# Hash sums in four quarters of 32 rows instead of two halves of 64, mask rows packed into 32

**Trace summary.** How to read it: one execution, slowest core, us unless ns; L and a number is a source line. 1 busy time by engine, 2 the same in 40 slices (tenths; PEclk the granted TensorE clock), 3 DMA queues, 4 the chain that set the end, 5 groups by cost and what they waited for, 6 DMA issues and landing times.

```text
span 727.4 us, 12342 instructions
## 1 busy us (share of the span) xinstructions
PE 706.6 (97%) x3924; PEld 607.5 (84%) x3924; DVE 395.0 (54%) x663; ACT 324.3 (45%) x634; POOL 406.5 (56%) x471
## 2 busy tenths in 40 slices
PE   6899999999999999999999999999999999999997
PEld 4666666666666599999999999989999999999996
DVE  4887888888787434432354444443352245444443
ACT  4678778787887421111243333331111134333332
POOL 4767878878777822524565455454351465554541
PEclk9899999999999999999999999999999999999999
DMA  7324433443332112011231111314101222111202
GB/s 230 85 85 137 118 92 98 137 117 91 98 101 100 55 44 86 22 43 51 73 88 58 58 58 58 130 50 139 72 22 43 64 58 87 58 58 63 81 15 87
DMA packets 25115, 58.33 MB, mean 80 GB/s; under 512 B 3476, under 2 KB 5524, under 8 KB 25096
## 3 DMA queue, kind: packets, MB, share of 16 engines
q1 hardware_dynamic: 23368, 54.94, 25.1%
q10 hardware_dynamic: 1728, 3.15, 1.2%
HBM read 51.43 MB, written 3.15 MB: 75 GB/s over the span
## 4 chain that ended last, share of the span: by engine, by line
PE 80%; DVE 13%; issue 4%; ACT 1%; DMA 1%; SPq 1%; DVEq 0%
PE bank L891 22%; PE bank L890 21%; PE bank L889 21%; PE bank L828 6%; PE bank L814 4%; DVE minus_max L682 4%; DVE pt L659 3%; DVE row_alone L668 3%; PE bank L845 3%; PE bank L848 2%; DVE k_mask L649 2%; PE bank L801 1%; DMA k_raw<-k_t 1%; ACT weights L507 1%; DVE row_sum_eps L674 0%
## 5 line engine op out<-in xcount | busy, mean ns | idle before, releaser
L346 POOL TENSOR_TENSOR gate_cell<-identity 1x1 f32<-1x1 f32 x151 | 29.8, 197 | 262.3 <-PE bank L891 240.4
L682 DVE TENSOR_REDUCE minus_max<-bank 128x1 f32<-128x768 f32 x96 | 91.3, 952 | 36.8 <-PE bank L848 36.3
L439 POOL TENSOR_TENSOR ring_low<-ring_raw,ring_high 128x512 fp32r<-128x512 f32 (+2 forms) x52 | 105.8, 2035 | 4.3
L507 ACT ACTIVATE weights<-bank,minus_max 128x768 f32<-128x768 f32 x96 | 86.5, 901 | 37.3 <-DVE minus_max L682 34.4
L889 PE MATMUL bank<-x_high,ring_high 128*128 x288 | 96.4, 335 | 0.0
L890 PE MATMUL bank<-x_low,ring_high 128*128 x288 | 96.3, 334 | 0.0
L891 PE MATMUL bank<-x_high,ring_low 128*128 x288 | 96.3, 334 | 0.0
L389 POOL TENSOR_SCALAR weights<-weights,row_inv,row_uniform 128x768 f32<-128x768 f32 x96 | 92.9, 973 | 0.0
L814 PE MATMUL bank<-identity,weights 128*128 128x128 f32 x576 | 84.4, 278 | 7.7 <-DVE pt L659 6.0
L891 PE MATMUL bank<-y_high,ring_low 128*128 128x384 f32 x256 | 86.8, 339 | 0.0
L890 PE MATMUL bank<-y_low,ring_high 128*128 128x384 f32 x256 | 86.7, 339 | 0.0
(11 more groups left out here) (91 smaller groups left out, 1352.2 us busy)
## 6 DMA issues: line engine op xcount, KB each, us to landing
ring_raw<-w_up SPq DMA_DIRECT2D x12, 768.0 KB, 4.4
ring_raw<-w_in SPq DMA_DIRECT2D x32, 256.0 KB, 2.7
out_raw<-w_out SPq DMA_DIRECT2D x32, 256.0 KB, 2.6
q_raw<-q_t SPq DMA_DIRECT2D x16, 384.0 KB, 5.0
k_raw<-k_t SPq DMA_DIRECT2D x16, 384.0 KB, 5.8
both_raw<-q_t SPq DMA_DIRECT2D x16, 192.0 KB, 3.2
both_raw<-k_t SPq DMA_DIRECT2D x16, 192.0 KB, 3.4
v_raw<-v_r SPq DMA_DIRECT2D x16, 192.0 KB, 2.4
```

The source lines that it names most:

```text
L439: nc.gpsimd.tensor_tensor(ring_low[n][:, 0:cols], ring_raw[n][:, 0:cols], ring_high[n][:, 0:cols].bitcast(F32), ALU.subtract).then_inc(rin ...
L507: nc.scalar.activation(weights[:, i, :].rearrange("p (j k) -> p j k", j=2), bank[:, 2 * (i % 2):2 * (i % 2) + 2, 0:HALF], ACT.Exp, bias=mi ...
L682: nc.vector.tensor_reduce(minus_max[:, s:s + 1], bank[:, 2 * (i % 2):2 * (i % 2) + 2, 0:HALF], AX.XY, ALU.max, negate=True).then_inc(max_r ...
```

**Starting point.**

- time, median of 3: 729.1 us (728.87 to 730.17)
- the profiled execution: 729.24 us, its span 727.4 us
- PE (matmul) busy: 706.6 us, 97%
- DVE busy: 395.0 us, 54%
- ACT busy: 324.3 us, 45%
- POOL busy: 406.5 us, 56%
- granted TensorE clock: 0.995 of full speed
- chain that ended last: PE 80%, DVE 13%, issue 4%, ACT 1%
- of it L801 (sum_bits), L649 (take_bits): 1%, 2%
- of it L682 (maximum), L659 (copy), L668 (statistics): 4%, 3%, 3%

**Task.**

```python
q_bits = (np.einsum('bhsd,dk->bhsk', q, proj) > 0)      # proj is 64 x 6
k_bits = (np.einsum('bhsd,dk->bhsk', k, proj) > 0)
mask = q_bucket[:, :, :, None] == k_bucket[:, :, None, :]
scores = scale * np.matmul(q, k.transpose(0, 1, 3, 2))
scores = np.where(mask, scores, -1000000000.0)
scores = scores - np.max(scores, axis=-1, keepdims=True)
attn = np.exp(scores)
attn = attn / (np.sum(attn, axis=-1, keepdims=True) + 1e-09)
...
h = np.maximum(np.maximum(x @ w1, x @ w2), x @ w3)      # x is 1536 x 512, w1 is 512 x 768
x = h @ w_out
...
h = x @ w_in                                            # w_in is 512 x 2048
g = np.where(h >= 1, h, np.where(h <= -1, 0.0, (h + 1) ** 2 / 4))
out = g @ w_out
```

**Patch.** The sums of a head come in four matmuls of 32 output rows and 192 tokens each, into the four groups of 32 PSUM partitions, where there were two of 64 rows and 384 tokens. The constant rows move from 38 to 43 to rows 20 to 25, so that all mask rows lie in the first 32. DVE takes the bits in four operations of 26 rows and 192 columns instead of two of 44 rows and 384 columns. What waits for the bits waits for four counts a head. The first head's query rows are taken with a floor and a scale by row. POOL fills k_mask with the penalty in one memset, where it made a zero fill and then a second memset; DVE sets six small constants more.

```diff
--- before.py
+++ after.py
@@ -37,7 +37,7 @@
 
 
 
-KEY_ROW, QUERY_ROW, CONST_ROW = 0, 8, 44
+KEY_ROW, QUERY_ROW, CONST_ROW = 0, 8, 26
 
 
 def pair_row(bits):
@@ -70,7 +70,9 @@
     PAIR_ROW = pair_row(BITS)
     LAG_NORM, LAG_T, LAG_PV, LAG_OUT = GROUP, TILES, 2 * TILES, 3 * TILES
     BURST = 2
-    BIT_ROWS = 64
+    BIT_ROWS = 32
+    QUARTERS = P // BIT_ROWS
+    QUARTER = S // QUARTERS
     assert S == 768 and D == 64 and HEADS == 16 and UNITS % SLOTS == 0
 
     held = []
@@ -93,6 +95,8 @@
     ring_low = [sb(f"ring_low{i}", [P, UP_COLS], F32R) for i in range(2)]
     identity = sb("identity", [P, P])
     proj_sides = sb("proj_sides", [P, BIT_ROWS])
+    first_floor = sb("first_floor", [BIT_ROWS, 1])
+    first_scale = sb("first_scale", [BIT_ROWS, 1])
     proj_pairs = sb("proj_pairs", [D, BIT_ROWS])
     bit_scale = sb("bit_scale", [P, 1])
     minus_one = sb("minus_one", [P, 1])
@@ -266,7 +270,7 @@
 
         def move_bits(h, n):
 
-            sp.wait_ge(bits_parts, 2 * h + 2)
+            sp.wait_ge(bits_parts, QUARTERS * h + QUARTERS)
             sp.dma_start(q_mask[n][PAIR_ROW:PAIR_ROW + 2 * BITS, :].bitcast(F32),
                          k_mask[n][QUERY_ROW:QUERY_ROW + 2 * BITS, :].bitcast(F32)).then_inc(bits_moved[n], 16)
 
@@ -347,13 +351,10 @@
 
 
         for n in two:
-            nc.gpsimd.memset(k_mask[n][0:D, :].bitcast(F32), 0.0)
+            nc.gpsimd.memset(k_mask[n][0:D, :].bitcast(F32), -PENALTY).then_inc(mask_zeros[n], 1)
             nc.gpsimd.memset(q_mask[n][0:D, :].bitcast(F32), 0.0).then_inc(mask_zeros[n], 1)
-            pool.wait_ge(mask_zeros[n], 1)
+            pool.wait_ge(mask_zeros[n], 2)
             nc.gpsimd.memset(q_mask[n][KEY_ROW:KEY_ROW + BITS, :].bitcast(F32), -PENALTY).then_inc(mask_zeros[n], 1)
-
-            pool.wait_ge(mask_zeros[n], 2)
-            nc.gpsimd.memset(k_mask[n][D // 2:D, :].bitcast(F32), -PENALTY).then_inc(mask_zeros[n], 1)
             pool.wait_ge(mask_zeros[n], 3)
         nc.gpsimd.memset(identity[:, :], 0.0).then_inc(pool_zeros, 1)
         pool.wait_ge(pool_zeros, 1)
@@ -619,7 +620,9 @@
     def _(dve):
         nc.vector.memset(warm[:, :], 0.0).then_inc(warm_ready, 1)
         nc.vector.memset(warm_tile[:, :].bitcast(F32), 0.0).then_inc(warm_ready, 1)
-        nc.vector.memset(bit_scale[:, :], 1.0)
+        nc.vector.memset(bit_scale[:, :], 2 * PENALTY)
+        nc.vector.memset(first_floor[:, :], 0.0)
+        nc.vector.memset(first_scale[:, :], 1.0)
         nc.vector.memset(minus_one[:, :], -1.0)
         nc.vector.memset(one_half[:, :], 0.5)
 
@@ -633,9 +636,13 @@
         nc.vector.memset(credit[:, 8:9], 0.0).then_inc(x_low_ready, 2)
         nc.vector.memset(credit[:, 5:6], 0.0).then_inc(dve_zeros, 1)
         dve.wait_ge(dve_zeros, 1)
-        nc.vector.memset(bit_scale[D // 2:D, :], 2 * PENALTY)
-        nc.vector.memset(bit_scale[D + D // 2:P, :], 2 * PENALTY).then_inc(dve_consts, 1)
+        for part in range(QUARTERS):
+            nc.vector.memset(bit_scale[part * BIT_ROWS:part * BIT_ROWS + PAIR_ROW, :], 1.0)
+        nc.vector.memset(first_scale[0:BITS, :], -PENALTY)
+        nc.vector.memset(first_floor[0:PAIR_ROW, :], 1.0).then_inc(dve_consts, 1)
         dve.wait_ge(dve_consts, 1)
+        nc.vector.memset(first_floor[0:BITS, :], -1.0).then_inc(dve_consts, 1)
+        dve.wait_ge(dve_consts, 2)
 
         dve.wait_ge(q_high, 1)
         nc.vector.tensor_tensor(q_main[0][0:D, :], q_raw[0][0:D, :], q_main[0][0:D, :].bitcast(F32),
@@ -644,9 +651,10 @@
         def take_bits(h, n):
 
             dve.wait_ge(bits_summed, h + 1)
-            for j in two:
-                rows = slice(j * BIT_ROWS, j * BIT_ROWS + CONST_ROW)
-                nc.vector.tensor_scalar(k_mask[n][0:CONST_ROW, j * HALF:(j + 1) * HALF], bank[rows, 6 + n, 0:HALF],
+            for part in range(QUARTERS):
+                rows = slice(part * BIT_ROWS, part * BIT_ROWS + CONST_ROW)
+                cols = slice(part * QUARTER, (part + 1) * QUARTER)
+                nc.vector.tensor_scalar(k_mask[n][0:CONST_ROW, cols], bank[rows, 6 + n, 0:QUARTER],
                                         0.0, bit_scale[rows, :], ALU.is_gt, ALU.mult).then_inc(bits_parts, 1)
 
         def bring_second(pair, s, begun):
@@ -701,8 +709,9 @@
                                        ALU.mult, ALU.subtract).then_inc(k_low, 1)
         take_bits(0, 0)
         dve.wait_ge(first_bits_summed, 1)
-        nc.vector.tensor_scalar(q_mask[0][D // 2:D, :].rearrange("p (j k) -> p j k", j=2),
-                                bank[D // 2:D, 2:4, 0:HALF], 0.0, 1.0, ALU.is_gt, ALU.mult).then_inc(bits_moved[0], 16)
+        nc.vector.tensor_scalar(q_mask[0][0:BIT_ROWS, :].rearrange("p (j k) -> p j k", j=2),
+                                bank[0:BIT_ROWS, 2:4, 0:HALF], first_floor[:, :], first_scale[:, :],
+                                ALU.is_gt, ALU.mult).then_inc(bits_moved[0], 16)
         dve.wait_ge(mask_zeros[1], 3)
         slots(0, 0, False)
         slots(1, 1, False)
@@ -797,9 +806,9 @@
             pe.wait_ge(both_loaded[n], 32 * index + 32)
             if begun:
                 pe.wait_ge(evicted, 2 * h - 6)
-            for j in two:
-                last = mm(bank[j * BIT_ROWS:(j + 1) * BIT_ROWS, 6 + n, 0:HALF], proj_sides[:, :],
-                          both_raw[n][:, j * HALF:(j + 1) * HALF], start=True, stop=True)
+            for part in range(QUARTERS):
+                last = mm(bank[part * BIT_ROWS:(part + 1) * BIT_ROWS, 6 + n, 0:QUARTER], proj_sides[:, :],
+                          both_raw[n][:, part * QUARTER:(part + 1) * QUARTER], start=True, stop=True)
             last.then_inc(bits_summed, 1)
 
         def transpose_half(pair, s, j, first):
@@ -837,7 +846,7 @@
             if i == 0:
                 pe.wait_ge(q_low, h + 1)
                 pe.wait_ge(k_low, h + 1)
-                pe.wait_ge(bits_parts, 2 * h + 2)
+                pe.wait_ge(bits_parts, QUARTERS * h + QUARTERS)
                 pe.wait_ge(bits_moved[n], 16 * pair + 16)
                 pe.wait_ge(high_moved[n], 16 * pair + 16)
             tile = slice(i * P, (i + 1) * P)
```

**Forecast.** The prediction took each attention head's path to run partly on TensorE, partly on DVE. From 729.1 us it took 3.8 us for shorter sums and added 1.2 us of DVE cost: 726.5 us, range 723.5 to 732.0 us.

**Outcome.** About level: a run takes 0.46% less time than it did.

The changed kernel took 726.23 us (median of 6 runs, 726.12 to 727.3), the kernel before beside it 729.11 us. The ratio is 0.9954, with a 95% interval of 0.9938 to 0.9970: 0.46% faster, 2.9 us, close to the forecast of 726.5 us. The profiled execution of the changed kernel took 727.3 us.

A forecast was written before the change was run, and what follows sets the result against it.

The forecast's parts named there:

- a balance inside the attention: Attention, first 235 us: shorter hash sums save 3.8 us, longer DVE bit taking leaves 1.2 us on the path.
- only the attention is touched: Whole kernel: the change affects just the attention, 16 heads in the first 235 us.
- The saving on TensorE: Hash sums in the attention: 0.65 us a head falls to 0.33 or 0.45 us; 0.25 us in 15 heads, 3.8 us.
- each head: Hash sums on the TensorE path: a shorter sum lets DVE's maximum begin earlier, 0.25 us saved in all 15 heads.
- The side-by-side run of the four matmuls: Hash sums on TensorE: four matmuls of 32 rows and half the columns run together in different column groups, about 0.33 us.
- the prediction's other value: Hash sums on TensorE: about 0.45 us a head if weight loads set the pace, instead of about 0.33 us.
- The cost on DVE: Bit taking in the attention: four operations of about 430 ns, 1.72 us a head for 1.22, 7.5 us in 15 heads.
- The claim that this cost is swallowed: Statistics operation after the bits: held by POOL's key cut, its hold shortens by 0.5 us; 0.08 us a head stays, 1.2 us.
- The start: Start of the kernel: no gain; DVE's longer bit taking uses up POOL's two saved memsets and the shorter sums.
- The strongest way to the other side: Attention: POOL's hold moves with DVE or is none, 7.5 us stay against 3.8 saved, 732.8 us; slower by over 0.2%: 0.30.

The follow-up runs named there:

- The last three kernels: Kernel before with y, cut g and all behind moved (730.25 us), y and out moved (727.86 us), or all dense tensors 64 bytes up (730.48 us); beside 729.97 us.

**Why the prediction was right in number and mostly wrong in its reason.**

The change cut the hash sums of the attention into four quarters. The prediction forecast 726.5 us from a balance inside the attention: shorter sums on TensorE against more DVE work that a wait would swallow. The kernel went from 729.11 to 726.23 us. The main cause is another one: the change made small tensors smaller, so that the tensors of the dense layers moved 192 bytes down in SBUF, and TensorE starts the matmuls over y (the input of the second dense layer) every 174.0 ns on average instead of every 176.8 ns, with nothing that it waits for. That is shown both ways. The kernel before, with nothing changed but the addresses, took 726.61 us (ratio 0.9955). The changed kernel with 192 unused bytes that put the addresses back took 728.62 us (ratio 0.9986, interval 0.9969 to 1.0004). In the traces both kernels take 472.7 us for the dense layers at the old addresses and 470.3 us at the new ones. These 2.4 us are most of the 2.9 us. The prediction said that only the attention is touched; that sentence is the step that failed, and that the number came out is in good part luck.

Point by point:

- The saving on TensorE was put at 0.25 us in each of 15 heads, 3.8 us. One head's sums fell from 0.65 to 0.46 us, 0.19 us, a little less. The larger error is "each head". From the sixth head on, in every second head DVE is held for 2.0 us by POOL ahead of the sums and comes late to the maximum that follows them, so that shorter sums shorten nothing. With half the tokens left out of the sums of the kernel before, which takes 0.33 us from each head's, two heads became 0.29 us shorter, not 0.66. The side-by-side run of the four matmuls did come: by the records of the changed kernel they start 6 to 7 ns apart, in two rounds of four. 0.33 us wasn't reached; 0.46 us is near the prediction's other value, 0.45 us if weight loads set the pace, but that they do is not shown. The Trainium skill, "TensorE: Matmul & The Clock Gate", section "Measured speedup vs the span model", gives a pack as one matmul's time plus some 4 ns for each further tile; the 6 to 7 ns here are a little more.
- The cost on DVE was put at four operations of 430 ns and 0.5 us more a head. They took 410 ns each and 1.73 us for 1.25 us. This was right, and better than the rows it came from: on the line through 950 ns for 768 columns and 611 ns for 384, 192 columns take 441 ns.
- The claim that this cost is swallowed was right, and better than the 0.08 us a head left for it. The statistics operation behind it went from 0.65 to 0.17 us. With 0.47 us of DVE work added to the kernel before and nothing else, two heads took 29.19 us for 29.17 us. DVE's operation, 3 columns wide, ends when POOL's cut of the keys ends (208.92 and 208.90 us; with the added work 208.68 and 208.65 us), and POOL's start is set by ACT. The Trainium skill, "SBUF — State Buffer", section "SBUF: two separate sides", says that a GpSimd operation and a DVE operation that runs in a two-port mode share one pair of ports as an exclusive lock, which whichever starts first gets for the whole instruction. The ends agree with it; that DVE's operation runs in such a mode is shown by no run.
- What both together give in the attention: two heads went from 29.17 to 29.03 us in the changed kernel, and from the first maximum of the third head to the last maximum of the attention it is 1.0 us shorter; the forecast was 2.6 us (3.8 less 1.2). The addresses have no part in this: with them put back two heads of the changed kernel take 29.01 us, and the kernel before at the new addresses takes 29.19 us. With the addresses put back, the time fell by 0.14%, within its interval. So this part was over-sized by more than two, and its effect on the time is read from the traces only.
- The start was said to gain nothing. Its granted clock differed between the profiled runs (0.77 in the changed kernel, 1.00 before, in the first 15 us), so this stays open. DVE also sets seven small constants more there, not six: its 702 instructions for 663 are 32 bit operations and seven memsets.
- The strongest way to the other side, 7.5 us of DVE work on the path, did not come, for the reason given.

So the forecast was met by luck: 1.6 us too much in the attention stood against 2.4 us in a stage that it never looked at. The two parts read from the traces, 1.0 and 2.4 us, make 3.4 us. The 0.5 us between that and the measured 2.9 us isn't explained and may lie in the start: with the addresses put back, at the same mean clock (0.995) as the kernel before, the third head began 0.3 us later than there, though the clock was low at another time.

What in the addresses does it is settled in part. The measure is a block, the 24 matmuls over y that make one of the 32 chunks of hidden sums: 4243 ns before, 4168 ns in the changed kernel. An offset (start over a multiple of 256 bytes) of 32 for the dense layers' tensors, where it was 224, is enough, whatever the attention's tensors do: with the dense layers' tensors alone moved up by 64 bytes the block took 4168 ns. y alone at 32 isn't enough (4236 ns); y with out, the moving operand of the matmuls ahead of most blocks, is (4164 ns); y with g, their weights, in place of out is enough in the first batch only (4170, then 4237 ns). The last three kernels were executed and traced once each. In the kernel with y alone moved, five of the 32 chunks ran fast at the very addresses at which the others ran slowly. This fits a rhythm of the starts that a block inherits from the one ahead of it. That it is inherited is argued from this pattern; what in the chip makes the rhythm was not measured.

**What to carry to other kernels.**

When a small change moves the time by some tenths of a per cent, compare the stages that it doesn't touch first: here the length of the dense layers in both traces, 472.7 and 470.3 us, showed at once that 2.4 of 2.9 us were made behind the change. Ask of any change in the size of a tensor what it moves, and time it once more with a spacer that puts the other addresses back. And where an operation takes several times as long as its twin, look for what ends with it on another engine: if it is held, the hold can swallow work put ahead of it, as 0.47 us a head here; but a saving on the path that the held engine no longer waits for is swallowed as well.

**What the hardware showed that was not expected.**

- TensorE, never waiting by the trace and at full granted clock, starts 384-column matmuls with a new set of weights each every 173.3 ns or every 176.0 to 176.8 ns, by where their operands and those of the neighbouring matmuls lie in the partition. The slow rhythms repeat within 1 or 2 ns: 174 and 179 ns in turn at offset 32; four gaps of 178, 174, 180 and 175 ns at offset 224; five of 181, 176, 174, 174 and 175 ns at offset 0.
- A rounder address was no cure: with out, h, y and g at multiples of 256 bytes the block took 4238 ns, for 4243 ns before and 4164 ns in the best placement found.
- The sums over h keep 176.7 ns at offsets 224 and 32 (176.0 ns at 0), and the sums over x, whose place never changed, 173.3 ns in every kernel.
- A DVE operation of three columns takes 0.16 us when free and up to 2.05 us when not, and whenever it took more than 0.18 us it ended 24 to 35 ns behind an operation of POOL.
